# Copies of partial sums moved ahead of exponentials and roundings in one stage and its seam

**Trace summary.** One profiled execution on the slowest core, in us unless ns is written; L12 is line 12 of the kernel. 1 busy time (PEld: TensorE's weight loads), 2 busy tenths in 40 slices (PEclk: granted clock), 3 DMA queues, 4 the chain that ended last, 5 costly groups with the idle time before them and its releaser, 6 DMA issues.

```text
span 1662.5 us, 26804 instructions
## 1 busy us (share of the span) xinstructions
PE 1623.5 (98%) x10392; PEld 1541.8 (93%) x10392; DVE 1220.9 (73%) x1469; ACT 834.9 (50%) x1315; POOL 184.8 (11%) x185
## 2 busy tenths in 40 slices
PE   7999999999999999999999999999999899999999
PEld 5778999999999999999999999999998788888887
DVE  5768888886688754777777676776765887888876
ACT  7765555554455543444444453554553544444443
POOL 7654222220122000000000000000000000000000
PEclk9999999999999999999999999999999999999999
DMA  8994688879687557553333754433449744444442
GB/s 291 309 329 163 226 290 300 289 269 353 229 302 292 184 184 257 210 221 137 135 131 135 280 224 143 148 119 129 143 176 331 254 132 130 127 127 127 128 131 81
DMA packets 189757, 339.40 MB, mean 204 GB/s; under 512 B 14528, under 2 KB 132288, under 8 KB 189632
## 3 DMA queue, kind: packets, MB, share of 16 engines
q1 hardware_dynamic: 183520, 320.92, 55.3%
q10 hardware_dynamic: 6112, 16.78, 2.8%
HBM read 191.89 MB, written 145.75 MB: 203 GB/s over the span
## 4 chain that ended last, share of the span: by engine, by line
PE 74%; DVE 6%; DMA 4%; ACT 4%; issue 3%; SPq 1%; POOL 0%; ACTq 0%; DVEq 0%; POOLq 0%
PE pair L915 38%; PE pair L948 16%; PE pair L979 14%; PE pair L981 7%; DMA u_elu<-e 3%; DVE e L1599 1%; DVE s L1468 1%; ACT e L1236 1%; DVE ring L1392 1%; ACT e L1302 1%; DMA raw<-u_elu 1%; ACT e L1295 1%; DMA weight_items<-out_w 0%; DMA weight_items<-out_x 0%; ACT s L1257 0%
## 5 line engine op out<-in xcount | busy, mean ns | idle before, releaser
L915 PE MATMUL pair<-ring,wreg 128*128 128x384 f32 x5040 | 881.8, 335 | 11.0 <-ACT s L1257 2.3
L915 PEld LDWEIGHTS pair<-ring,wreg 128*128 128x128 f32 x5040 | 873.0, 188 | 18.9 <-ACT s L1257 4.2
L979 PE MATMUL pair<-wreg,ring 128*128 128x512 f32 x1008 | 357.6, 400 | 2.9 <-ACT s L1317 1.9
L1468 DVE TENSOR_TENSOR s<-s,pair 128x768 f32<-128x768 f32 (+1 forms) x216 | 190.6, 882 | 132.9 <-PE pair L915 102.2
L981 PE MATMUL pair<-wreg,ring 128*128 128x256 f32 x1008 | 283.7, 281 | 0.0
L948 PE MATMUL pair<-ring,wreg 128*128 128x384 f32 x1512 | 262.2, 334 | 0.0
L948 PEld LDWEIGHTS pair<-ring,wreg 128*128 128x128 f32 x1512 | 262.1, 188 | 0.0
L979 PEld LDWEIGHTS pair<-wreg,ring 128*128 128x128 f32 x1008 | 190.1, 189 | 50.7 <-ACT s L1317 2.2
L1392 DVE TENSOR_TENSOR ring<-raw,ring 128x1024 fp32r<-128x1024 f32 (+1 forms) x162 | 180.4, 1132 | 73.1 <-ACT ring L1112 57.9
L981 PEld LDWEIGHTS pair<-wreg,ring 128*128 128x128 f32 x1008 | 191.2, 190 | 0.0
L1236 ACT ACTIVATE e<-e 128x768 f32<-128x768 f32 x72 | 61.0, 847 | 179.4 <-DVE e L1599 179.4
(11 more groups left out here) (113 smaller groups left out, 1583.7 us busy)
## 6 DMA issues: line engine op xcount, KB each, us to landing
wreg<-weight_items SPq DMA_DIRECT2D x70, 512.0 KB, 6.6
raw<-u_elu SPq DMA_DIRECT2D x34, 1024.0 KB, 7.0
u_gated<-ub SPq DMA_DIRECT2D x144, 192.0 KB, 3.1
weight_items<-out_w SPq DMA_DIRECT2D x50, 512.0 KB, 4.9
weight_items<-out_x SPq DMA_DIRECT2D x48, 512.0 KB, 5.0
x_raw<-x_attention SPq DMA_DIRECT2D x48, 384.0 KB, 5.3
wreg<-weight_items ACTq DMA_DIRECT2D x28, 512.0 KB, 7.4
raw_k<-u_gated SPq DMA_DIRECT2D x6, 2304.0 KB, 8.3
```

What stands on the lines that cost most here:

```text
L915: mm = pe.matmul(dst[:, g, 0:NT], w[:, a, cols], ring[:, slot, b, kt, :], start=(i in STARTS and kt == a == b == 0), stop=(kt == 1 and a = ...
L979: pe.matmul(dst[:, 0, :], s[:, 0, 2 * c + kt, :], w[:, :, cols], start=(i in STARTS and c == kt == 0), stop=False, skip_group_check=True)
L1468: dve.tensor_tensor(acc, acc, pp, ALU.add).then_inc(s_comb, 1)
```

**Starting point.**

| | before |
|---|---|
| median of 3 runs | 1661.48 us (1658.79 to 1665.53) |
| the profiled execution's own time | 1664.77 us |
| its span | 1662.5 us |
| PE busy (matmuls) | 1623.5 us, 98% |
| DVE busy | 1220.9 us, 73% |
| ACT busy | 834.9 us, 50% |
| chain that ended last | PE 74%, DVE 6%, DMA 4%, ACT 4%, issue 3% |

**Task.**

```python
kv = np.einsum('bhsd,bhse->bhde', k, v)
out = np.einsum('bhsd,bhde->bhse', q, kv)
x = out / np.sqrt(np.mean(out * out, axis=-1, keepdims=True) + 1e-06) * g_norm
# (8, 8, 576, 64) -> (4608, 512)
x = (1.0 / (1.0 + np.exp(-(x @ w_gate)))) * (x @ w_val) @ w_mid      # 512 -> 1536 -> 512
h = x @ w_in                                                        # 512 -> 2048
g = np.where(h > 0.0, h, np.exp(np.minimum(h, 0.0)) - 1.0)          # ELU
y = g @ w_out                                                       # 2048 -> 512
```

**Patch.** In the ELU stage ScalarE's copy of P6 now comes ahead of the exponential of the first result in all units (before, only in every fourth). In the last ELU unit the rounding of the second input of the last stage moves behind the copy of P5, and VectorE's sum "S1" one place back. The two exponential buffers move up by 512 bytes, which frees the first accumulator of the last stage from them: its copy of P1 comes ahead of the last exponential of the ELU stage and waits for no ELU result. The first unit's copy of P6 waits for an ELU result that VectorE has made where it waited for a store to land, and its combination "22" comes one product's worth of work earlier in VectorE's order.

```diff
--- before.py
+++ after.py
@@ -187,8 +187,8 @@
                 ("s1b", [P, 2, NT], F32, 69 * KIB),
                 ("s5b", [P, 2, NT], F32, 72 * KIB),
                 ("s2b", [P, 2, NT], F32, 75 * KIB),
-                ("e0_3", [P, 2, NT], F32, 88 * KIB + 512),
-                ("e1_3", [P, 2, NT], F32, 91 * KIB + 512),
+                ("e0_3", [P, 2, NT], F32, 89 * KIB),
+                ("e1_3", [P, 2, NT], F32, 92 * KIB),
             ])
         with ExitStack() as stack:
             ring4, raw4_0, sum_4, raw4_1, s1_4, s2_4, s5_4, c21_4 = view(stack, [
@@ -1273,18 +1273,18 @@
                     load_out_items(BUF3[j], (P1,))
                 fill3(n, 0)
                 fill3(n, 1)
-                if j == UNITS3 - 1:
-                    copy_p6()
+                copy_p6()
                 exp(n, 0, e0)
                 fill3(n, 2)
-                if j < UNITS3 - 1:
-                    copy_p6()
-                fill3(n, 3)
+                if n < FIRST4 - 1:
+                    fill3(n, 3)
                 act.wait_ge(s_prod, prod(n, P5))
                 act.wait_ge(s_st[1], 16 * (n - 1))
                 act.activation(part["22"][:, :, :], PB[:, :, 0:NT], ACT.Copy).then_inc(s_snap, 1)
                 if last:
                     load_out_items(BUF3[j], (P5,))
+                if n == FIRST4 - 1:
+                    fill3(n, 3)
                 fill3(n, 4)
                 exp(n, 1, e1)
                 fill3(n, 5)
@@ -1301,6 +1301,11 @@
                 act.wait_ge(s_neg, n - FIRST3 + 1)
                 act.activation(e_3[1][:, :, :], e_3[1][:, :, :], ACT.Exp, scale=-1.0).then_inc(s_exp, 1)
 
+            def copy_out_p1(n):
+
+                act.wait_ge(s_prod, prod(n, P1))
+                act.activation(s1_4[:, :, :], wide(PA[n % 2]), ACT.Copy).then_inc(s_snap, 1)
+
             def out_unit(n):
 
                 vis = n - FIRST4
@@ -1309,15 +1314,15 @@
                         act.wait_ge(s_prod, prod(n - 1, P4))
                         act.wait_ge(s_st[3], out_stored(n - 1))
                         act.activation(c21_4[:, :, :], wide(PA[(n - 1) % 2]), ACT.Copy).then_inc(s_c21[3], 1)
-                    if i - 1 == P1:
-                        act.wait_ge(s_prod, prod(n, P1))
+                    if i - 1 == P1 and vis > 0:
                         act.wait_ge(s_st[0], out_stored(n))
+                        copy_out_p1(n)
+                    if i - 1 == P6:
+                        act.wait_ge(s_prod, prod(n, P6))
                         if vis == 0:
                             act.wait_ge(s_e, comb(n - 1 - FIRST3, "12"))
-                        act.activation(s1_4[:, :, :], wide(PA[n % 2]), ACT.Copy).then_inc(s_snap, 1)
-                    if i - 1 == P6:
-                        act.wait_ge(s_prod, prod(n, P6))
-                        act.wait_ge(s_st[2], out_stored(n))
+                        else:
+                            act.wait_ge(s_st[2], out_stored(n))
                         act.activation(s2_4[:, :, :], wide(PA[n % 2]), ACT.Copy).then_inc(s_snap, 1)
                     if i - 1 == P5:
                         act.wait_ge(s_prod, prod(n, P5))
@@ -1357,6 +1362,7 @@
             end_mid()
             for n in range(FIRST3, FIRST4):
                 elu_unit(n)
+            copy_out_p1(FIRST4)
             exp_c21(FIRST4 - 1)
             for n in range(FIRST4, UNITS):
                 out_unit(n)
@@ -1575,9 +1581,8 @@
                         sum_u2(0, "S2")
                     if 2 <= i < 6:
                         split_u2(0, i - 2)
-                    if i == 3:
+                    if i == 4:
                         sum_u2(0, "S1")
-                    if i == 4:
                         sum_u2(0, "S4")
                 if j == 1 and vis + 1 < NS and i in (0, 2, 3, 5):
                     sum_x(3, vis + 1, SUMS[(0, 2, 3, 5).index(i)])
@@ -1638,7 +1643,7 @@
                 for i in range(ITEMS):
                     if i - 1 == P2:
                         combine(n, "11", s1_4[:, :, :], wide(PC))
-                    if i - 1 == P7:
+                    if i - 1 == (P7 if vis > 0 else P5):
                         combine(n, "22", s5_4[:, :, :], wide(PA[n % 2]))
                     if i - 1 == P3:
                         combine(n, "12", s2_4[:, :, :], wide(PB))
```

**Forecast.** TensorE was taken to bound the kernel where the change acts, the gain being its short waits for copies: 7.7 + 1.7 + 1.6 + 1.3 = 12.3 us, less about 1.5, stated as 10.5 us: 1651 us, range 1646 to 1658.

**After the run.** Change in run time: -0.32%.

| | before | after |
|---|---|---|
| median | 1664.62 us (1658.02 to 1666.59, 20 runs) | 1658.11 us (1652.33 to 1664.78, 20 runs) |
| span of the profiled execution | 1662.5 us | 1653.7 us |
| ratio after / before | | 0.9968, 95% interval 0.9955 to 0.998 |

The change is a gain of 0.32%, 5.3 us by the ratio, half of the 10.5 us that were forecast. The pair of traces differs by 8.8 us, more than the timed runs do; why is part of what follows. The forecast of 1651 us started from 1661.48 us, the median of the first three runs of the kernel before.

What follows compares the result with a forecast made beforehand.

Steps and rivals of the forecast that it cites:

- 7.7 us for these waits: ELU stage: TensorE's twelve waits for the copy of P6, 4.2 + 3.5 us, should go with the copy first.
- The seam's 4.6 us: Seam to the last stage: gains of 1.7 us before P6, 1.6 us of lower clock and 1.3 us before P4.
- the wait of 2.24 us before P6: Seam: P6's wait for the copy of P1 shrinks, 0.5 us stays and 1.7 us goes.
- the wait of 1.3 us before P4: The wait for combination "22" before P4, 1.3 us, should go with the combination's earlier place.
- The 1.6 us of clock: Behind the seam's wait for P1's copy: lower clock for about 3.5 us, 1.6 us counted as lost and recovered.
- Less about 1.5 us for waits that return: Deduction from the summed gains of 12.3 us, for waits that return elsewhere: about 1.5 us.
- The way to the other side: Later exponentials delay VectorE; TensorE waits 0.7 us in each of 18 units: 5 us more, 1666 us; chance of slower 0.04.

**Why the prediction was wrong: a right saving, and a seam that gave nothing.**

Forecast were 1651 us and a gain of 10.5 us; measured were 1658.11 us against 1664.62 us, ratio 0.9968 (0.9955 to 0.998), 5.3 us. The main cause of the measured gain is the order of ScalarE's copy of P6 and its exponential in the ELU stage: with that order alone changed the kernel had the ratio 0.9962 (0.9949 to 0.9974), with everything else of the change and without it 0.9999 (0.9982 to 1.0015). The forecast was the sum of 7.7 us for these waits and 4.6 us for the seam to the last stage, less 1.5 us for waits that return. That makes 10.8, not 10.5; the slip changes nothing. The step that failed is the seam.

- **The ELU stage's waits: right, and reduced by waits that came back.** The prediction counted 7.7 us of waits for the copy of P6, in rows that began at 960 us; over the whole stage there were 8.4 us, and all went. In the same stage the waits for the copy of P1 rose from 4.7 to 5.7 us, those of the last unit fell from 2.3 to 1.4 us, and behind the longest wait, 2.63 us, TensorE's granted clock was at its lower level (1.2 GHz) for 3.4 us, at most 1.7 us lost. 8.4 - 1.0 + 0.9 - 1.7 = 6.6 us. From its first matmul to the first of the last stage it took 364.3 us before and 358.1 us after, 6.2 us less; in a second pair of traces 363.4 and 358.0 us.

- **The seam's 4.6 us: the step that failed.** The prediction said that the wait of 2.24 us before P6 would shrink to 0.5, that 1.6 us lost at a lower clock would come back, and that the wait of 1.3 us before P4 would go. It took the end of ScalarE's negated part, behind which the new copy of P1 starts, from the trace before, as if the change left it where it stood against TensorE. But that part stands at the end of a chain through VectorE, which starts with the landing of a store, and the change itself put one more sum of 1.22 us into that chain. Against the first matmul of the last stage VectorE came out of its wait for the store 0.6 us later than before (1.45 us ahead of that matmul before, 0.83 us after), and with the sum the negated part started 1.8 us later (4.49 us behind it before, 6.25 us after). That is all that was to be saved there: the copy of P1 came 7.0 us behind that matmul in both kernels (1304.40 and 1298.61 us), and the wait was 2.26 us. It isn't owed to the ELU stage's gain: with the parts at the seam alone the negated part started 6.12 us behind and the wait was 2.36 us, and with the ELU part alone the wait was 1.46 us. With the sum back in its place the wait before P6 vanished, the wait before P4 of the last ELU unit doubled from 1.0 to 2.0 us, and the ratio was 0.9969 (0.9956 to 0.9982).

- **The wait of 1.3 us before P4 did go, and others came.** P3 of the first output unit then waited 1.07 us, and the second unit 1.28, 0.84 and 0.61 us. In its first two units the last stage waited 3.5 us before, with at most 1.7 us of clock behind it, or 4.7 us in a second trace; after, it waited 6.1 and 5.3 us. Against that stands the 0.9 us saved in the last ELU unit. Why the later ones of these waits came isn't shown.

- **The 1.6 us of clock: not a term to bank on.** A second trace of the kernel before had no lower clock at the seam and the same span within 0.2 us; it waited 1.2 us for P6's copy instead. And in the kernel after a stretch at the lower clock stood behind a longer wait in the ELU stage, in both its traces.

- **"Less about 1.5 us for waits that return": near in sum.** By the sum above 1.8 us came back in the ELU stage, 1.7 of it as clock. Most of the waits for P1's copy were there before: 3.9 us in the last block, 4.2 after (3.0 and 3.6 us in second traces), and 0.8 us in the third unit, 1.6 after (0.9 and 2.6). Behind them VectorE's minimum waits for the store of the previous unit's result, which takes 9.1 us to land in the last block and 2.7 us in the quiet middle of the stage. With a buffer of its own for that result in the last block the ELU stage was 5.5 us shorter still, and the kernel took 1653.53 us, ratio 0.9941; on the kernel before the same buffer gave 3 us (ratio 0.9982).

- **The way to the other side, VectorE made late by later exponentials in all units, did not happen:** its combinations held up the weight loads in none of the stage's first 23 units.

- **The noise of one pair of traces.** The two first traces are 8.8 us apart, which would nearly have confirmed the forecast: 6.2 us in the ELU stage and 3.0 us in the last one, less 0.4 us ahead of them. In the last stage pairs of matmuls ran at 0.347 instead of 0.353 us, which gave 4.9 us against its longer waits: 921 of 1007 slow before, 186 after, 735 x 0.0066 us. A second trace of the kernel after had 720. That the change has any part in this isn't shown.

Open are: what decides the pace of the last stage behind a stall; which of the seam's edits costs and which gives, since but for the sum only the whole was measured; and what makes equal runs differ by up to 12 us. The stretch from the first matmul to the first of the first feed-forward stage varied from 125.8 to 131.1 us among traces of kernels that are equal in it, and that stage from 533.9 to 536.1 us.

The best kernel tried combines the ELU part with the buffer of its own: 1653.46 us in six runs, ratio to the kernel before 0.9937 (0.9916 to 0.9958). The whole change with that buffer does the same within the intervals.

**What to carry to other kernels.**

A wait that an engine's own order makes (a copy behind an exponential, with idle time around it) went in full here. A wait at the end of a chain through another engine didn't, because its release was read off the trace before the change while the change put work into that chain: for each wait that is to go, add up the new release from the last thing that the change doesn't move, and where that is a DMA's landing, free it, here with 3 KiB of buffer. And compare two kernels stage by stage and in more than one trace each before crediting a difference of half a per cent to an edit.

**What the runs showed of the hardware.**

**Two paces of the same matmuls.** In the last stage an unbroken sequence of matmuls of 512 and 256 columns, each with its own weight load, ran at 0.3467 or at 0.3533 us a pair, at a granted clock of 1.00 in both. The pattern of the slow one repeats every six matmuls (start to start 240, 120, 236, 114, 232, 118 ns), that of the fast one stays within 230 to 233 and 112 to 118 ns. In the ten traces with this order the pace changed 31 times, 30 of them at a stall in which a pair took 0.44 us or more, the other at one of 0.36 us; more than half of the stalls changed nothing. All 1007 pairs slow would cost 6.6 us. With every second pair in turned order the pace was 0.3484 us throughout.

The Trainium skill, in TensorE: Matmul & The Clock Gate, section Back-to-back issue gap, gives an isolated gap of columns / 2.4 GHz and some 2.5 ns, and says that in a stream weight loads and matmuls set the spacing together. From the isolated gap such a pair would take 0.325 us, an estimate; both measured paces are longer, and here the measurement decides.

**A stall can cost twice, or not.** Behind the stalls of 2.24 us (before), 2.63 and 2.47 us (after, two traces) the granted clock was at 1.2 GHz for 3.4 us, and weight loads took 0.33 instead of 0.19 us. Behind stalls of 1.97 us (before), 1.94 us (the second trace), 2.26 us (after, at the seam), 2.36 us (the seam's parts alone) and 2.58 us (the second trace of the kernel after, at 969 us) it stayed at 2.4 GHz. So the length of the stall alone didn't decide it.

**Idle weight loads as the measure of a wait.** The matmuls' own idle time before P7 in the ELU stage added up to 4.2 us for the copies of P6, the weight loads' to 8.4 us. That the stage became 6.2 and 5.5 us shorter in two pairs of traces, with some 1.8 us given back in the first, is nearer to the latter. The Trainium skill, in Perfetto Trace Analysis, section Identifying the Most-Contended Engine, says that the matmuls' busy share is a poor measure of how near TensorE is to its peak, because matmuls are pipelined, and names the weight loads' busy share as one of two better ones. It speaks of busy shares and not of waits; for the waits this trace points the same way.
